# First two expert steps of chunk 0 in plain fp32 products, with the order and timing of the weight splits and raw weight loads changed to fit

## What was changed

The two expert steps 0 and 1 of chunk 0 take the raw fp32 weights, the unsplit xr and the unsplit hid, one fp32 product instead of three fp32r products. Their hidden tiles are no longer split. The raw weights of these steps (pairs 0 to 2) are still split for later chunks, but pairs 3 to 5 come ahead of them in the order (ORDER1). The low and high parts of several weight pairs are made one step later. Raw loads from the seventh on wait until k of chunk 1 has landed, and loads 9 to 11 wait until the two plain steps are through. The five filler products ahead of step 0 (WARM_LAST) are dropped.

```diff
@@ -69,7 +69,7 @@
 LATER = 1
 SECOND_DIAG = 11
 
-WARM_FIRST, WARM_LEVEL, WARM_TAIL, WARM_BETWEEN, WARM_LAST = 16, 3, 0, 7, 5
+WARM_FIRST, WARM_LEVEL, WARM_TAIL, WARM_BETWEEN, WARM_LAST = 16, 3, 0, 7, 0
 CONSTS = C + T + NM * T // 2
 STEP_W = 2 * DM
 NSTEPS = 3 * NJ // 2
@@ -102,13 +102,14 @@
 
 
 
+NATIVE = 2
+ORDER1 = [3, 4, 5, 0, 1, 2, *range(6, NSTEPS)]
 ORDER2 = sorted(range(NSTEPS), key=free_step)
 
 EARLY_HI = {0: (0, 1, 2, 3), 17: (4,), 19: (5,)}
 EARLY_LO = {13: (0, 1, 2), 28: (3, 4)}
-FIRST_HI = {0: (6, 7), 1: (8, 9), 2: (10,), 5: (11, 12), 6: (13,), 7: (14, 15), 8: (16,), 9: (17,)}
-FIRST_LO = {0: (5,), 1: (6,), 2: (7,), 3: (8,), 4: (9, 10), 5: (11,), 6: (12, 13), 7: (14,), 8: (15,), 9: (16,),
-            10: (17,)}
+FIRST_HI = {0: (6,), 1: (7,), 2: (8,), 3: (9,), 4: (10,), 5: (11, 12), 6: (13,), 7: (14, 15), 8: (16,), 9: (17,)}
+FIRST_LO = {1: (5,), 2: (6,), 3: (7,), 4: (8, 9), 5: (10,), 6: (11, 12), 7: (13, 14), 8: (15,), 9: (16,), 10: (17,)}
 
 
 def h_slots():
@@ -331,6 +332,10 @@
                 return part[:, q % 2, k]
             return part[:, :, k]
 
+        def split_h_n(i):
+
+            return i + 1 - NATIVE
+
         def h_part(i, part):
             first, wide = H_SLOT[i]
             return part[:, first:first + wide].rearrange("p a t -> p (a t)")
@@ -375,7 +380,7 @@
 
         def weight_parts(n):
 
-            s = n if n < NSTEPS else ORDER2[n - NSTEPS]
+            s = ORDER1[n] if n < NSTEPS else ORDER2[n - NSTEPS]
             return weight_tiles(w_hi, s), weight_tiles(w_lo, s), raw1[:, n % RAW_SLOTS] if n < NSTEPS else raw2[:, s]
 
         def low_part(engine, queue, n):
@@ -434,7 +439,10 @@
 
                 if s >= RAW_SLOTS:
                     wait_split(sp, s - RAW_SLOTS)
-                sp.dma_start(raw1[:, s % RAW_SLOTS], wts1[s // 3, :, s % 3].rearrange("p (a f) -> p a f", a=2))\
+                    if ORDER1[s - RAW_SLOTS] < 3:
+                        sp.wait_ge(out_done, NATIVE)
+                t, part = divmod(ORDER1[s], 3)
+                sp.dma_start(raw1[:, s % RAW_SLOTS], wts1[t, :, part].rearrange("p (a f) -> p a f", a=2))\
                   .then_inc(raw1_in[s], 16)
 
             load_r(0)
@@ -458,6 +466,7 @@
             load_v(1)
             load_r(1)
             load_k(1)
+            sp.wait_ge(k_in, 32)
             for s in range(RAW_SLOTS, NSTEPS):
                 raw_load(s)
             for q in range(1, NQ):
@@ -587,6 +596,7 @@
                 act.wait_ge(y_done, chunk_n(q, c))
                 if c == 0:
                     act.wait_ge(xlo_done, KD * q)
+                    act.wait_ge(val_done, NATIVE)
                 t = slice(c * C, (c + 1) * C)
                 yy = y_rows(q, c)
                 nc.scalar.activation(y3[0:ROWS, t], yy[:, KD, :], ACT.Copy)
@@ -704,8 +714,10 @@
             def step(n, j):
                 i = n * NJ + j
                 act.wait_ge(gate_done, i + 1)
-                if i >= 2:
-                    act.wait_ge(hlo_done, i - 1)
+                if i >= NATIVE + 2:
+                    act.wait_ge(hlo_done, split_h_n(i - 2))
+                elif i >= 2:
+                    act.wait_ge(out_done, i - 1)
                 nc.scalar.activation(hid[:, i % 2, 0:width(n)], g_ps[:, 0:width(n)],
                                      ACT.Copy if ITEMS[n][0] else ACT.Silu).then_inc(gated_done, 1)
                 if n + 1 < NQ:
@@ -718,12 +730,13 @@
                             split_half_hi(1, k)
                         else:
                             split_item_hi(n + 1, k)
-                act.wait_ge(hid_done, i + 1)
-                free = h_freed_by(i)
-                if free is not None:
-                    act.wait_ge(out_done, free + 1)
-                nc.scalar.activation(h_part(i, h_hi), hid[:, i % 2, 0:width(n)], ACT.Copy)\
-                  .then_inc(hhi_done, 1)
+                if i >= NATIVE:
+                    act.wait_ge(hid_done, i + 1)
+                    free = h_freed_by(i)
+                    if free is not None:
+                        act.wait_ge(out_done, free + 1)
+                    nc.scalar.activation(h_part(i, h_hi), hid[:, i % 2, 0:width(n)], ACT.Copy)\
+                      .then_inc(hhi_done, 1)
                 if n + 1 < NQ:
                     attention(n + 1, place_of(n, 3 * j + 1))
                     attention(n + 1, place_of(n, 3 * j + 2))
@@ -926,9 +939,10 @@
                             split_item_lo(n + 1, k)
                 if n + 1 < NQ:
                     attention(n + 1, place_of(n, 3 * j + 1))
-                dve.wait_ge(hhi_done, i + 1)
-                nc.vector.tensor_tensor(h_part(i, h_lo), both, h_part(i, h_hi).bitcast(F32), ALU.subtract)\
-                  .then_inc(hlo_done, 1)
+                if i >= NATIVE:
+                    dve.wait_ge(hhi_done, split_h_n(i))
+                    nc.vector.tensor_tensor(h_part(i, h_lo), both, h_part(i, h_hi).bitcast(F32), ALU.subtract)\
+                      .then_inc(hlo_done, 1)
                 if n + 1 < NQ:
                     attention(n + 1, place_of(n, 3 * j + 2))
                 if 0 < n <= NQ and j == 0:
@@ -1113,9 +1127,38 @@
                 nc.tensor.matmul(o.rearrange("p (o t) -> p o t", o=2), w_hi[w][:, f], both, start=start, stop=False)
                 return nc.tensor.matmul(o[:, 0:N], w_lo[w][:, f], both[:, 0], start=False, stop=stop)
 
-            def up(n, j, mat, bank):
+            def raw_tile(s, part, k):
+
+                return raw1[:, ORDER1.index(s) % RAW_SLOTS, part, k * P:(k + 1) * P]
+
+            def native_up(j, mat, bank):
+
                 for k in range(KD):
                     if j == 0 and mat == 0:
+                        pe.wait_ge(xn_done, k + 1)
+                    last = nc.tensor.matmul(bank[:, 0:N], raw_tile(j, mat, k), xr[:, k],
+                                            start=k == 0, stop=k == KD - 1)
+                return last
+
+            def native_down(j):
+
+                pe.wait_ge(hid_done, j + 1)
+                for m in range(KD):
+                    last = nc.tensor.matmul(o_ps[m][:, 0:N], raw_tile(2, j, m), hid[:, j % 2, 0:N],
+                                            start=j == 0, stop=False)
+                last.then_inc(out_done, 1)
+
+            def first_two_sums(o, w, f, both):
+
+                nc.tensor.matmul(o[:, 0:N], w_hi[w][:, f], both[:, 0], start=False, stop=False)
+                nc.tensor.matmul(o[:, N:2 * N], w_hi[w][:, f], both[:, 1], start=False, stop=False)
+                return nc.tensor.matmul(o[:, 0:N], w_lo[w][:, f], both[:, 0], start=False, stop=False)
+
+            def up(n, j, mat, bank):
+                if n == 0 and j < NATIVE:
+                    return native_up(j, mat, bank)
+                for k in range(KD):
+                    if mat == 0 and j == (0 if n else NATIVE):
                         pe.wait_ge(xlo_done, x_split_n(n, k))
                     last = three(bank[:, 0:width(n)], (slice(None), mat, j), slice(k * P, (k + 1) * P),
                                  x_cols(n, k, x_hi), x_cols(n, k, x_lo), k == 0, k == KD - 1)
@@ -1123,12 +1166,17 @@
 
             def down(i):
                 n, j = divmod(i, NJ)
-                pe.wait_ge(hlo_done, i + 1)
+                if i < NATIVE:
+                    native_down(j)
+                    return
+                pe.wait_ge(hlo_done, split_h_n(i))
                 for m in range(KD):
                     if j == 0 and n:
                         pe.wait_ge(o_copied, KD * (n - 1) + m + 1)
                     w, f = (slice(None), 2, j), slice(m * P, (m + 1) * P)
-                    if n < NQ:
+                    if i == NATIVE:
+                        last = first_two_sums(o_ps[m], w, f, h_both[:, :, H_SLOT[i][0]])
+                    elif n < NQ:
                         last = two_sums(o_ps[m][:, :], w, f, h_both[:, :, H_SLOT[i][0]], j == 0, j == NJ - 1)
                     else:
                         last = three(o_ps[m][:, 0:width(n)], w, f, h_part(i, h_hi), h_part(i, h_lo),
@@ -1142,7 +1190,10 @@
 
                 if n in (0, NQ):
                     s = 3 * (j // 2) + (2 if kind == "down" else j % 2)
-                    wait_split(pe, NSTEPS + ORDER2.index(s) if n else s)
+                    if n == 0 and j < NATIVE:
+                        pe.wait_ge(raw1_in[ORDER1.index(s)], 16)
+                    else:
+                        wait_split(pe, NSTEPS + ORDER2.index(s) if n else ORDER1.index(s))
 
             def keep_warm(count):
 
```

## The program it belongs to

```python
# per batch (2) and head (8), 768 tokens, head size 48
for t in range(S):
    cur = kt outer vt
    y[t] = rt @ (state + u * cur)
    state = wt[:, None] * state + cur
x  = y as [1536 tokens, 384]
xn = x / sqrt(mean(x*x) + 1e-6) * rms_g
x  = (silu(xn @ w_gate) * (xn @ w_val)) @ w_out      # expert layer 1, d_ff 1536
out = ((x @ w_a) * (x @ w_b)) @ w_out2               # expert layer 2, d_ff 1536
```

## Where the time went without the edit

| what | value |
|---|---|
| time, median of 3 | 573.99 us |
| profiled execution | 573.64 us, span 571.8 us |
| TensorE (PE) busy in the span | 553.1 us (97%) |
| VectorE (DVE) busy | 299.2 us (52%) |
| ScalarE (ACT) busy | 235.7 us (41%) |
| 34.70 to 47.40 us: PE / DVE busy of 12.70 us | 10.73 / 11.00 us |
| 47.40 to 61.00 us: PE / DVE busy of 13.60 us | 12.04 / 13.04 us |
| 61.00 to 73.00 us: PE / DVE busy of 12.00 us | 12.00 / 7.92 us |
| 73.00 to 100.00 us: PE / DVE busy of 27.00 us | 25.41 / 20.36 us |
| granted TensorE clock, all of these | 1.00 |

### One profiled run, no edit

One profiled execution on the slowest core, in us unless ns is written; L12 is line 12 of the kernel. 1 busy time (PEld: TensorE's weight loads), 2 busy tenths in 40 slices (PEclk: granted clock), 3 DMA queues, 4 the chain that ended last, 5 costly groups with the idle time before them and its releaser, 6 DMA issues.

```text
span 571.8 us, 13932 instructions
## 1 busy us (share of the span) xinstructions
PE 553.1 (97%) x5974; PEld 487.7 (85%) x5974; DVE 299.2 (52%) x555; ACT 235.7 (41%) x511; POOL 103.2 (18%) x132
## 2 busy tenths in 40 slices
PE   7889999999999999999999999999999999999997
PEld 7788888898889888988899998888888888888886
DVE  6989787937693678458644676312232212312211
ACT  2673864455355436552753555221142122322122
POOL 5945122520352046005200000000000000000000
PEclk9999999999999999999999999999999999999999
DMA  7653350021102110210006500000001000010001
GB/s 210 197 178 87 95 144 19 19 62 36 34 3 62 35 36 2 67 30 4 2 8 261 236 2 1 0 1 0 1 0 56 1 1 0 2 55 1 0 1 55
DMA packets 10621, 28.64 MB, mean 50 GB/s; under 512 B 1760, under 2 KB 4672, under 8 KB 9792
## 3 DMA queue, kind: packets, MB, share of 16 engines
q1 hardware_dynamic: 10160, 27.17, 15.0%
q10 hardware_dynamic: 400, 0.58, 0.4%
HBM read 24.90 MB, written 2.36 MB: 48 GB/s over the span
## 4 chain that ended last, share of the span: by engine, by line
PE 79%; DVE 12%; issue 4%; ACT 3%; POOL 1%; DVEq 0%; ACTq 0%; POOLq 0%
PE g_ps L1107 8%; PE v_ps L1107 8%; PE g_ps L1108 8%; PE g_ps L1109 8%; PE v_ps L1109 8%; PE v_ps L1108 7%; PE o_ps L1113 7%; PE o_ps L1107 4%; PE o_ps L1108 4%; PE o_ps L1109 4%; PE o_ps L1114 3%; PE a_ps L982 2%; DVE arena L768 2%; DVE arena L840 2%; DVE w_lo L385 2%
## 5 line engine op out<-in xcount | busy, mean ns | idle before, releaser
L920 DVE TENSOR_TENSOR hid<-v_ps,hid 128x256 f32<-128x256 f32 (+1 forms) x108 | 55.3, 512 | 192.0 <-PE v_ps L1109 171.6
L725 ACT ACTIVATE h_both<-hid 128x256 fp32r<-128x256 f32 (+1 forms) x108 | 52.8, 488 | 171.0 <-DVE hid L920 167.2
L1107 PE MATMUL g_ps<-x_hi,w_hi 128*128 128x256 f32 (+1 forms) x324 | 105.2, 325 | 2.6 <-ACT hid L709 2.1
L1107 PE MATMUL v_ps<-x_hi,w_hi 128*128 128x256 f32 (+1 forms) x324 | 105.2, 325 | 0.0
L1109 PE MATMUL v_ps<-x_hi,w_lo 128*128 128x256 f32 (+1 forms) x324 | 103.0, 318 | 0.4 <-issue 0.4
L1108 PE MATMUL g_ps<-x_lo,w_hi 128*128 128x256 f32 (+1 forms) x324 | 103.1, 318 | 0.0
L1109 PE MATMUL g_ps<-x_hi,w_lo 128*128 128x256 f32 (+1 forms) x324 | 103.0, 318 | 0.0
L1108 PE MATMUL v_ps<-x_lo,w_hi 128*128 128x256 f32 (+1 forms) x324 | 103.0, 318 | 0.0
L709 ACT ACTIVATE hid<-g_ps 128x256 f32<-128x256 f32 (+1 forms) x108 | 49.0, 453 | 124.3 <-PE g_ps L1109 123.9
L521 POOL TENSOR_TENSOR arena<-arena 112x256 f32<-112x256 f32 x82 | 76.6, 946 | 109.9 <-PE a_ps L982 97.4
L930 DVE TENSOR_TENSOR h_both<-hid,h_both 128x256 fp32r<-128x256 f32 (+1 forms) x108 | 58.6, 543 | 46.4 <-ACT h_both L725 46.1
(11 more groups left out here) (97 smaller groups left out, 691.7 us busy)
## 6 DMA issues: line engine op xcount, KB each, us to landing
x<-wts SPq DMA_DIRECT2D x18, 384.0 KB, 3.9
arena<-wts SPq DMA_DIRECT2D x6, 1152.0 KB, 11.7
arena<-w_t SPq DMA_DIRECT2D x6, 448.0 KB, 3.9
arena<-r_t SPq DMA_DIRECT2D x12, 192.0 KB, 3.7
arena<-k_t SPq DMA_DIRECT2D x5, 448.0 KB, 4.6
arena<-v_s SPq DMA_DIRECT2D x5, 384.0 KB, 3.3
out<-x SPq DMA_DIRECT2D x4, 384.0 KB, 3.4
arena<-v_first SPq DMA_DIRECT2D x2, 384.0 KB, 4.1
```

Of the source, the lines that this page charges most:

```text
L725: nc.scalar.activation(h_part(i, h_hi), hid[:, i % 2, 0:width(n)], ACT.Copy)\
L920: nc.vector.tensor_tensor(both, v_ps[:, 0:width(n)], both, ALU.mult).then_inc(hid_done, 1)
L1107: nc.tensor.matmul(o, w_hi[w][:, f], hi, start=start, stop=False)
```

## Expected

The prediction took TensorE, busy 97% of the span, as the bound, with VectorE driving the chain from 34.7 to 61 us. Terms -2.4 + 0.85 + 0.9 and some absorbed gave about -1 us: 572.9 us, range 570.6 to 575.2.

## Measured

New time over old: 1.0038, so close to no change.

| | before | after |
|---|---|---|
| time, median of 15 runs each | 573.99 us | 576.61 us |
| profiled execution, span | 571.8 us | 575.1 us |
| TensorE busy | 553.1 us | 551.9 us |
| VectorE busy | 299.2 us | 297.9 us |
| ScalarE busy | 235.7 us | 235.1 us |

The ratio of the times is 1.0038, with a 95% interval of 1.0027 to 1.005: the kernel is 0.38% slower, about 2.2 us. Every engine is busy for less time than before, so the loss is waiting.

A forecast was written before the change was run, and what follows sets the result against it.

The forecast's parts named there:

- no change of over 0.5%: Whole kernel: time within 0.5% of before, chance 0.70; faster by over 0.5% 0.20, slower 0.10.
- The gain in steps 0 to 3: 34.7 to 61 us: hidden-tile subtractions and weight split leave VectorE's chain, 2.3 to 2.8 us; net kernel gain 1.5 to 2.
- 0.85 us of dearer products: Steps 0 and 1: exposed part of 1.3 us added TensorE work, after step 0's earlier start swallows its gate and value products.
- The second of the two splits: VectorE behind step 1: the weight split there only moves, while the hidden tile's subtraction goes.
- price of 0.43 us a product: TensorE, steps 0 and 1: a plain fp32 product of 256 columns takes 0.43 us, against three fp32r passes of 0.12.
- the earlier start of step 0: Step 0 begins 1 us earlier, but chunk 1's level 0 still waits for ScalarE's scaling of k, ending at 37.76 us.
- The loss behind step 7: VectorE after step 7: two low parts instead of one, 0.96 us more ahead of the product at 81.86 us.
- The late loads: Later raw loads push chunk 2's loads by some 3 us, which their slack covers.
- The strongest way to a slower end: Steps 7 to 10: TensorE waits for weights, late repacking holds chunk 1's norm; some 3 us lost, 576.5 us.
- some absorbed: Sum of the forecast: unsized part taking -2.4 + 0.85 + 0.9 to about -1 us.

The follow-up runs named there:

- both tables: Kernel before with the change's tables of high and low parts and its load wait for k of chunk 1, no plain products: 576.36 us, ratio 1.0037.

## Afterwards

### Why the prediction was wrong

The main cause of the outcome: the high parts of weight pairs 9 and 10 (fp32r copies on ScalarE, 0.84 us each) now stand behind expert steps 3 and 4. There ScalarE already had no idle time between the attention's copies and the activation that the next step's hidden product (VectorE's product of gate and value) waits for. With the high parts of pairs 7 to 10 made later in the kernel before, and the low part of pair 10 after them as it must be, every product as before, the kernel took 576.21 us against 574.15 us, a ratio of 1.0038, and the hidden products of steps 4 and 5 came 0.76 and 0.88 us later. With the change's other table and load wait but the high parts left in their old places it took 574.4 us, ratio 1.0007, against 1.0037 with both tables; these two intervals don't overlap. The rest of the slowdown is a second low part (a subtraction on VectorE) behind step 7, and part of both is paid for by a low part taken out from behind step 0.

The prediction was 572.9 us in a range of 570.6 to 575.2, no change of over 0.5% and rather faster. It came out at 576.61 us, 0.38% slower and outside the range. Point by point:

- **ScalarE was left out of the sum.** This is the step that failed. The forecast followed the moved splits on VectorE only, and put nothing for the high parts that move with them. They are +0.76 + 0.88 = +1.64 us. Where they would land could be read ahead from the profile before: ScalarE went from the attention's copies, ending at 60.35 us, straight to the activation of step 4 at 60.37 us, and from those ending at 65.69 us to that of step 5 at 65.71 us. The gaps of 0.02 us say that the activation slips by the whole copy; that the hidden product and TensorE behind it slip with it, the runs show. TensorE idled 1.43 us between the hidden products of steps 3 and 5 before, 2.57 us with the copies moved alone, and 1.44 us with the other table and the copies in their old places. The change puts them there because three of the six raw slots hold the weights of the two plain steps until their last down product, which ends at 51.60 us; the raw weights of pairs 9 to 11 can't be loaded sooner. The whole change with the high parts behind their old steps was not measured.

- **The gain in steps 0 to 3 was put to the wrong work and too high.** The forecast took 2.3 to 2.8 us off the chain, one subtraction of a hidden tile and one weight split (0.53 + 0.87 us) for each plain step, and added 0.85 us of dearer products: about -1.5 us. The second of the two splits should not have been in it: the split behind step 1 is only exchanged for another, as the forecast itself says. The trace shows -0.89 us. A kernel with the moved weight splits and no plain product has the same -0.90 us, and one that moved low parts only -0.87 us. So the one term that counts is the low part of pair 5, 0.95 us on VectorE, gone from behind step 0.

- **The plain products themselves are neutral.** Their price of 0.43 us a product was right (three of them took 1.29 us in the chain of waits). The whole change has ratio 1.0038, and its tables and load wait without plain products, new weight order or dropped filler products 1.0037. What the plain products save on VectorE and add on TensorE cancels: to within 0.01 us by step 3 in the traces, to within about 0.2% in the times. The two were not measured apart. That the earlier start of step 0 would end in a wait for ScalarE's scaling of k was right: the wait grew from 0.50 to 1.10 us.

- **The loss behind step 7 had the right mechanism and too small a size.** Forecast was one more low part, 0.9 us, ahead of the hidden product of step 8. It measured +1.35 us. Putting back a single low part there took 1.18 us of that away in the trace. The second subtraction itself is 0.87 us of it. The other part is that GpSimd's tree for chunk 2, started at 81.48 us by its late load, runs beside the pair, which took 2.38 us where two undisturbed ones take 1.8.

- **The late loads** were forecast some 3 us later and covered by slack. The first load for chunk 2 went out 4.9 us later behind step 0. By themselves the late loads cost nothing that shows: with the pair kept and the loads 3.9 us earlier behind step 0 the kernel took 576.66 us, as the pair fell to 1.83 us and VectorE's state update beside the tree rose from 1.11 to 1.65 us.

- **The strongest way to a slower end** was named as waits for the later splits in steps 7 to 10, 576.5 us. That the time is close to it is luck: most of the loss came earlier, in steps 3 to 5, by another engine.

The terms of the forecast, -2.4 + 0.85 + 0.9, sum to -0.65 us, and "some absorbed" took it to -1; no run shows that part. The measured stretches behind the start of step 0 are -0.89 + 1.64 + 1.35 + 0.08 = +2.18 us, and the measured ratio is worth 2.2 us. Behind step 8 kernels that are alike there drift by -0.1 to +1.2 us against the kernel before. It limits how far an effect of under 1 us shows in the time: the single low part behind step 7 moved its stretch by 1.18 us in the trace and the ratio only from 1.0038 to 1.0034, within the intervals.

### What to carry to other kernels

Before work is moved between steps, list for each engine that gets some of it the gap ahead of its next instruction on the chain, step by step: here, at gaps of 0.02 us, two copies that had cost nothing that shows behind steps 1 and 2 cost 1.64 us. A change that looks like one of arithmetic may be one of buffers, and its time that of the schedule that the buffers force; build the schedule alone, with the old arithmetic, to see which it is. A term taken from the chain is worth only what stays ahead to the end: 0.87 us gained in the first steps by the low parts alone was gone at step 8, where VectorE and GpSimd met at another moment.

### What was not expected of the hardware

- GpSimd and VectorE can slow each other when both combine two tiles of on-chip memory. In the run with only low parts moved, a subtraction took 0.84 instead of 0.42 us and a pair of state updates 1.64 instead of 1.16 us beside GpSimd's tree. The tree in turn took 4.39 us beside the pair of low parts in the kernel after, and 3.79 us in the kernel before. Which of the two loses time differs: in the kernel before the subtraction at 77.85 us took its 0.42 us, and the tree's 112x32 product that ran beside it took 0.57 us, against 0.24 us for the same product in the kernel with the loads made early (80.20 us), where one of VectorE's two operands was TensorE's output (a_ps). The Trainium skill, "SBUF — State Buffer", section "SBUF: two separate sides", says that a VectorE operation with two on-chip inputs and a GpSimd operation that reads this memory take turns on a port pair, each holding it for the whole instruction. The traces agree in so far as, with the tree started 2.9 us earlier against the hidden product of step 7, 0.55 us moved from one operation to another and their chain stayed as long.

- The start of the first expert step moved by 1.6 us between executions with the same program up to there. The profiled execution of the kernel after had this in two stretches (window and its length, then busy time and count of TensorE, of its weight loads, VectorE, ScalarE and GpSimd, the granted clock, DMA share, GB/s):

```profile
20.00:25.00 5.00, 3.38 (x56) 2.67 (x56) 3.65 (x7) 3.91 (x13) 4.07 (x7) 0.95 0.74 199
25.00:30.00 5.00, 5.00 (x60) 4.46 (x57) 4.96 (x5) 3.02 (x7) 4.57 (x5) 0.71 0.79 214
```

  and its first attention products took longer than in the kernel before, 2.60 instead of 1.53 us for 24 passes (the kernel before first):

```profile
25.70 1.53 PE L1055 MATMUL y_ps<-arena 128*64 128x128 f32 x24
```
```profile
25.71 2.60 PE L1069 MATMUL y_ps<-arena 128*64 128x128 f32 x24
```

  The granted clock was 0.71 in a stretch in which TensorE was busy all 5 us, so part of it ran at 1.2 GHz and not 2.4, after one with 0.95 in which it had been busy 3.38 of 5 us. In the kernel before it fell between 10 and 20 us (granted 0.86 and 0.80), while VectorE was busy for 9.33 of these 10 us. The 24 passes start at 25.71 us in the kernel after and at 25.70 us in the kernel before, and the group behind them 1.08 us later (28.14 against 27.06 us): the fall, not the change, makes up the 1.03 us ahead of step 0. The two other kernels with the same program up to there, at a granted clock of 1.00 from 20 us on, took 1.53 us for the same passes. From 34.7 us on the granted clock was 1.00 in both up to 100 us, so in this execution dropping the five filler products cost no clock there.
